# One block with one test of the fallback in place of three blocks, and a last tile stored in three parts

## The chip, the cores and the metric

The kernel runs on one core of one Trainium2 chip. The metric is the device time of one execution in microseconds (us). The median of three runs of the kernel before is 1074.47 us (1074.39 to 1074.82).

## What is computed

A complex gated linear attention, then two feed-forward layers. Cut to what matters:

```python
# B, H, S, D = 4, 8, 768, 48
mag = sqrt(a_re**2 + a_im**2); scale = minimum(mag, 0.999) / (mag + 1e-6)
for t in range(S):                       # for each batch and head, state D x D
    S_re, S_im = ar*S_re - ai*S_im + outer(k[t], v[t]), ar*S_im + ai*S_re
    y[t] = q[t] @ S_re
x = y.transpose(0, 2, 1, 3).reshape(3072, 384)
h = x @ moe_w_in;  x = maximum(0.01*h, h) @ moe_w_out          # 384 -> 2048 -> 384
h = x @ moe2_w_in; out = where(h > 0, h, exp(min(h, 0)) - 1) @ moe2_w_out
```

## The kernel before

The program has three parts, each a block of its own, one after the other. `fused` does all the work for usual inputs: attention in 24 chunks of 128 positions, and both layers in tiles of up to 512 tokens. Every product of the layers is three matmuls, of the high and low halves of the operands (`w_hi`, `w_lo`, `g_hi`, `g_lo`). A tile has 16 items (`FC`), one for each 128 of the 2048 inner features: `up(n)` makes `ph`, ACT and DVE make `gf`, `g_hi` and `g_lo` of it, and `down(n)` adds the item's share of the output to four accumulators in PSUM, `acc0`, `acc1`, `acc2` and `even` (`accs[3]`), one for each 128 tokens of a tile of the second layer, in that order. A loop over slots `a`, written out by hand, sets the order on each engine.

When a tile has ended, `result(T)` copies its accumulators to `res`, two on ACT and two on DVE, and SP stores `res` by one DMA (`store_out`, 768 KB for a tile of the second layer). The last tile is number 12 of 0 to 12, and it is finished in the last slot, after which no engine has anything else to do in `fused`. SP ends `fused` with a wait for all stores.

Within `fused`, in the middle of the run, DVE writes a flag `weak`: 1 when the gates are so small or large that this method isn't exact. `attention_any` and `mlps_any`, the second and third block, are the general path that computes everything again. SP, ACT and DVE of the second block, and SP, ACT, DVE and PE of the third, load the flag from SBUF into a register and, where it is 0, jump over the body. It is 0 for the inputs that are timed. At the end of every block all engines meet in a barrier: each drains, reports, and waits for the release. In the profile those rows have the line of the block's `with ExitStack()`: L70 for `fused`, L853 for `attention_any`, L975 for `mlps_any`. The lines of the tests are L875, L900 and L909 in the second block, L1061, L1120, L1189 and L1240 in the third.

Of the kernel before, what the change touches and what calls it, by code (L numbers as in the profile page):

```python
# [8 lines left out]
ALU = mybir.AluOpType  # L9
ACT = mybir.ActivationFunctionType  # L10

P = 128
# [12 lines left out]
def fused(nc, q, k, v, a_re, a_im, weights, out, hidden, weak):  # L25
# [44 lines left out]
    with ExitStack() as ctx:  # L70
# [5 lines left out]

        def sem(name):
            return ctx.enter_context(nc.semaphore(name))
# [66 lines left out]

        block = ctx.enter_context(nc.Block())


# [25 lines left out]
        def _(sp):  # L174
# [69 lines left out]

            load_gates(0)
# [3 lines left out]
            for a in range(SLOTS):  # L249
                if (m := chunk_at(a, 3)) is not None and m >= 1:  # L250
                    load_qk(m)
                if (n := weight_at(a + 1)) is not None:
                    load_weights(n)
                if (m := chunk_at(a, -2)) is not None and m >= 2:
                    load_gates(m)
                if (T := finished_at(a)) is not None:
                    if T < T1:
                        store_hidden(T)
                    else:
                        store_out(T)  # L260
# [8 lines left out]
        def _(act):  # L269
# [27 lines left out]
            def split_g(n):  # L297
# [4 lines left out]
                sc.copy(gs[0][:, n % 2, 0:size], gf[:, n % 2, 0:size]).then_inc(g_hi, 1)  # L302

# [98 lines left out]
            for a in range(SLOTS):  # L402
                if (m := chunk_at(a, 7)) is not None:
                    end_roots(m)
                if (T := finished_at(a)) is not None:
                    result(T)
# [24 lines left out]
                if (m := chunk_at(a, 11)) is not None:  # L431
                    channels_out(m, 0)


        @block.vector
        def _(dve):
# [27 lines left out]
            def split_g(n):  # L464
# [3 lines left out]
                                  ALU.subtract).then_inc(g_lo, 1)  # L468

# [138 lines left out]
            def verdict():  # L608
# [5 lines left out]
                step(vec.tensor_scalar(weak[:], flags[:], 0.5, None, ALU.is_lt))  # L614

            dve.wait_ge(const_ready, 8)
            for a in range(SLOTS):
                if (m := chunk_at(a, 6)) is not None:
                    decays(m)
                if (T := finished_at(a)) is not None:  # L620
                    result(T)
# [32 lines left out]
                if (m := chunk_at(a, 4)) is not None:  # L654
                    gains(m)

# [24 lines left out]
        def _(pe):  # L681
# [18 lines left out]
            def down(n):  # L700
# [8 lines left out]
                for m in range(TB if layer else KC):  # L709
                    for i, (hi, lo) in enumerate(PARTS):  # L710
# [3 lines left out]
                        ins = mm(o, lhs, rhs, start=j == 0 and i == 0, stop=j == FC - 1 and i == 2)  # L714
                ins.then_inc(f_used, 1)
# [126 lines left out]


def attention_any(nc, q, k, v, a_re, a_im, X, weak, scratch):


# [6 lines left out]
    with ExitStack() as ctx:  # L853
        def sb(name, shape, dt=F32):
            return ctx.enter_context(nc.sbuf_tensor(name, shape, dt))

        def sem(name):
            return ctx.enter_context(nc.semaphore(name))
# [12 lines left out]
        block = ctx.enter_context(nc.Block())  # L871

        @block.sync
        def _(sp):
            with sp.If(sp.value_load(weak[0:1, 0:1], min_val=0, max_val=1) > 0):  # L875
                sp.sem_inc(y_ready, 1)
                sp.sem_inc(y_stored, 16)
                with sp.Fori(0, B) as b:
                    with sp.Fori(0, CN) as c:
                        n = b * CN + c  # L880
                        sp.wait_ge(y_ready, n + 1)
                        for dst, src in ((ar, a_re), (ai, a_im), (qs, q), (ks, k)):
                            for h in range(H):
                                sp.dma_start(dst[h * R:(h + 1) * R, :, :],
                                             src[b, h, bass.ds(c * TC, TC), :].unsqueeze(0).broadcast_to([R, TC, D])) \
                                    .then_inc(loaded, 16)
                        for h in range(H):
                            sp.dma_start(vs[h * R:(h + 1) * R],
                                         v[b, h, bass.ds(c * TC, TC), :].rearrange("t (r e) -> r t e", e=ER)) \
                                .then_inc(loaded, 16)  # L890
                        sp.wait_ge(y_ready, n + 2)
                        sp.dma_start(scratch[:, bass.ds(n * TC, TC)].rearrange("(p e) t -> p e t", e=ER), y[:]) \
                            .then_inc(y_stored, 16)
                sp.wait_ge(y_stored, (B * CN + 1) * 16)
                sp.dma_start(X[:, :, :], scratch.rearrange("(c p) t -> p c t", p=P)).then_inc(x_back, 16)
                sp.wait_ge(x_back, 16)

        @block.scalar
        def _(act):
            with act.If(act.value_load(weak[0:1, 0:1], min_val=0, max_val=1) > 0):  # L900
                with act.Fori(0, B * CN) as n:
                    act.wait_ge(m2_ready, n + 1)
                    nc.scalar.activation(mag[:], m2[:], ACT.Sqrt).then_inc(mag_ready, 1)

        @block.vector
        def _(dve):
            vec = nc.vector
            NORM, STEP = 7, 8
            with dve.If(dve.value_load(weak[0:1, 0:1], min_val=0, max_val=1) > 0):  # L909
                dve.sem_inc(step_chain, 1)  # L910
                with dve.Fori(0, B) as b:
                    dve.wait_ge(step_chain, b * (S * STEP) + 1)
                    vec.memset(st[:], 0.0).then_inc(zeroed, 1)
                    with dve.Fori(0, CN) as c:
                        n = b * CN + c
                        dve.wait_ge(loaded, n * (16 * LOADS) + 16 * LOADS)
                        dve.wait_ge(zeroed, b + 1)
                        vec.tensor_tensor(gain[:], ar[:], ar[:], ALU.mult)
                        vec.tensor_tensor(mag[:], ai[:], ai[:], ALU.mult).then_inc(norm_chain, 1)
                        dve.wait_ge(norm_chain, n * NORM + 1)  # L920
                        vec.tensor_tensor(m2[:], gain[:], mag[:], ALU.add).then_inc(norm_chain, 1)
                        dve.wait_ge(norm_chain, n * NORM + 2)
                        vec.tensor_scalar(m2[:], m2[:], TINY, None, ALU.max).then_inc(m2_ready, 1)
                        dve.wait_ge(mag_ready, n + 1)
                        dve.wait_ge(y_stored, n * 16 + 16)
                        vec.tensor_scalar(gain[:], mag[:], MAG_EPS, None, ALU.add).then_inc(norm_chain, 1)
                        dve.wait_ge(norm_chain, n * NORM + 3)
                        vec.reciprocal(gain[:], gain[:]).then_inc(norm_chain, 1)
                        dve.wait_ge(norm_chain, n * NORM + 4)
                        vec.scalar_tensor_tensor(gain[:], mag[:], MAG_MAX, gain[:], ALU.min, ALU.mult) \  # L930
                            .then_inc(norm_chain, 1)
                        dve.wait_ge(norm_chain, n * NORM + 5)
                        vec.tensor_tensor(ar[:], ar[:], gain[:], ALU.mult).then_inc(norm_chain, 1)
                        vec.tensor_tensor(ai[:], ai[:], gain[:], ALU.mult).then_inc(norm_chain, 1)
                        with dve.Fori(0, TC) as i:
                            base = (n * TC + i) * STEP + 1

                            def row(x):

                                return x[:, bass.ds(i, 1), :].broadcast_to([P, 2 * ER, D])  # L940

                            def flat(x):
                                return x[:].rearrange("p r e d -> p (r e) d")

                            def chained(ins, m):
                                ins.then_inc(step_chain, 1)
                                dve.wait_ge(step_chain, base + m)

                            dve.wait_ge(norm_chain, n * NORM + NORM)
                            dve.wait_ge(step_chain, base)  # L950
                            vec.tensor_tensor(flat(t1), flat(st), row(ar), ALU.mult).then_inc(step_chain, 1)
                            vec.tensor_tensor(flat(t2), flat(st), row(ai), ALU.mult).then_inc(step_chain, 1)
                            vs_i = vs[:, bass.ds(i, 1), :].rearrange("p t e -> p (t e)")
                            chained(vec.tensor_tensor(kv[:], ks[:, bass.ds(i, 1), :].broadcast_to([P, ER, D]),
                                                      vs_i.unsqueeze(2).broadcast_to([P, ER, D]), ALU.mult), 3)
                            vec.tensor_tensor(st[:, 0], t1[:, 0], t2[:, 1], ALU.subtract).then_inc(step_chain, 1)
                            chained(vec.tensor_tensor(st[:, 1], t1[:, 1], t2[:, 0], ALU.add), 5)
                            chained(vec.tensor_tensor(st[:, 0], st[:, 0], kv[:], ALU.add), 6)
                            chained(vec.tensor_tensor(kv[:], st[:, 0],
# [317 lines left out]
```

## Time and profile before

| what | value |
|---|---|
| median of three runs | 1074.47 us |
| the profiled execution's own time | 1074.73 us |
| its span, first to last instruction | 1073.0 us |
| PE busy | 1024.8 us, 96% of the span |
| DVE, ACT busy | 681.4 us (64%), 582.9 us (54%) |
| mean granted TensorE clock | 0.985 of full speed |

The span is what the trace covers; 1.7 us of the execution's time lie outside it. Times in all views count from the span's start. Register, branch, semaphore and DMA-issuing instructions are rows of the engine's queue (SPq, ACTq, DVEq, PEldq) and not counted as busy.

### The profile page before, as it was taken

The page shows a single profiled execution, that of the slowest core. Times are in us where ns is not written, and L with a number is a line of the kernel's source. Part 1 is how long each engine was busy: PE and PEld are TensorE (multiplying, and loading weights), DVE is VectorE, ACT ScalarE, POOL GpSimd, SP SyncE. Part 2 cuts the span into 40 slices and gives each one's busy share as a digit, 9 for nine tenths or more (in the row PEclk, how much of TensorE's full clock was granted, in tenths as well). Part 3 has the DMA queues.
Part 4 walks back from the last instruction along what each step waited for, and adds up shares of the span by engine and source line. Part 5 has one row for each costly group of instructions (what it writes and reads, how often), then busy time and mean ns, then how long its engine had stood idle before and what let it go on. Part 6 is the DMA issues. An engine that isn't in the chain of part 4 may idle for free.

```text
span 1073.0 us, 18116 instructions
## 1 busy us (share of the span) xinstructions
PE 1024.8 (96%) x6966; PEld 917.2 (85%) x6966; DVE 681.4 (64%) x1326; ACT 582.9 (54%) x1095; POOL 2.8 (0%) x17
## 2 busy tenths in 40 slices
PE   1789999999999999999999999999999999999995
PEld 1578999998888888888888899999999999999995
DVE  5989988887677777777653366545445454444442
ACT  7878888776677667766542355323333233332321
POOL 1000000000000000000000000000000000000000
PEclk9869999999999999999999999999999999999998
DMA  6554433232223222421010054001010010100000
GB/s 114 123 117 112 75 68 59 40 70 43 38 38 68 38 46 45 74 38 23 7 32 1 26 166 127 29 1 60 1 59 1 1 60 1 60 1 1 30 1 32
DMA packets 176012, 51.56 MB, mean 48 GB/s; under 512 B 151472, under 2 KB 172080, under 8 KB 175920
## 3 DMA queue, kind: packets, MB, share of 16 engines
q1 hardware_dynamic: 175920, 50.35, 21.7%
q8 instruction: 56, 0.92, 0.4%
q14 instruction: 36, 0.29, 0.1%
HBM read 40.89 MB, written 9.44 MB: 47 GB/s over the span
## 4 chain that ended last, share of the span: by engine, by line
PE 90%; DVE 4%; ACT 3%; issue 1%; DMA 0%; POOL 0%; SPq 0%; DVEq 0%; POOLq 0%; ACTq 0%
PE ph L696 37%; PE acc L714 32%; PE even L714 5%; PE odd L802 2%; PE even L770 2%; PE odd L770 2%; PE even L762 2%; PE odd L762 2%; PE even L781 1%; PE chain L722 1%; PE even L790 1%; PE even L794 1%; PE even L785 1%; PE chain L746 1%; PE chain L736 1%
## 5 line engine op out<-in xcount | busy, mean ns | idle before, releaser
L696 PE MATMUL ph<-x_hi,w_hi 128*128 128x512 f32 (+2 forms) x624 | 239.5, 384 | 0.5 <-DVE x_lo L597 0.5
L467 DVE TENSOR_TENSOR g_lo<-gf,g_hi 128x512 fp32r<-128x512 f32 (+2 forms) x208 | 134.8, 648 | 165.7 <-ACT g_hi L302 165.7
L696 PE MATMUL ph<-x_hi,w_lo 128*128 128x512 f32 (+2 forms) x624 | 235.7, 378 | 0.0
L696 PE MATMUL ph<-x_lo,w_hi 128*128 128x512 f32 (+2 forms) x624 | 235.1, 377 | 0.0
L302 ACT CAST g_hi<-gf 128x512 fp32r<-128x512 f32 (+2 forms) x208 | 122.0, 586 | 171.4 <-PE even L714 128.3
L294 ACT ACTIVATE gx<-ph 128x512 f32<-128x512 f32 (+2 forms) x208 | 117.4, 565 | 141.0 <-PE ph L696 140.8
L696 PEld LDWEIGHTS ph<-x_hi,w_hi 128*128 128x128 f32 x624 | 117.8, 189 | 20.2 <-issue 5.4
L696 PEld LDWEIGHTS ph<-x_hi,w_lo 128*128 128x128 f32 x624 | 117.6, 188 | 19.7
L696 PEld LDWEIGHTS ph<-x_lo,w_hi 128*128 128x128 f32 x624 | 117.8, 189 | 15.5
L714 PE MATMUL acc<-g_hi,w_hi 128*128 128x512 f32 (+2 forms) x336 | 126.1, 375 | 0.6 <-DVE g_lo L467 0.6
L714 PE MATMUL acc<-g_hi,w_lo 128*128 128x512 f32 (+2 forms) x336 | 121.2, 361 | 0.0
L714 PE MATMUL acc<-g_lo,w_hi 128*128 128x512 f32 (+2 forms) x336 | 121.0, 360 | 0.0
L460 DVE TENSOR_SCALAR gx<-gx 128x512 f32<-128x512 f32 x96 | 41.1, 428 | 99.3 <-ACT gx L294 99.3
L714 PE MATMUL acc<-w_lo,g_hi 128*128 128x384 f32 x288 | 97.5, 338 | 0.0
L714 PE MATMUL acc<-w_hi,g_hi 128*128 128x384 f32 x288 | 97.2, 338 | 0.0
L714 PE MATMUL acc<-w_hi,g_lo 128*128 128x384 f32 x288 | 96.9, 336 | 0.0
L458 DVE TENSOR_TENSOR gf<-ph,gx 128x512 f32<-128x512 f32 (+2 forms) x112 | 68.2, 609 | 26.7 <-ACT gx L294 26.7
L714 PEld LDWEIGHTS acc<-g_hi,w_lo 128*128 128x128 f32 x336 | 63.3, 188 | 7.9
L714 PEld LDWEIGHTS acc<-g_hi,w_hi 128*128 128x128 f32 x336 | 63.5, 189 | 7.3 <-DVE g_lo L467 0.8
L714 PEld LDWEIGHTS acc<-g_lo,w_hi 128*128 128x128 f32 x336 | 63.5, 189 | 6.7
L462 DVE SCALAR_TENSOR_TENSOR gf<-ph,gx 128x512 f32<-128x512 f32 x96 | 66.4, 692 | 3.3
L276 ACT ACT_TABLE_LOAD x51 | 65.4, 1283 | 4.6 <-POOL endmin L677 3.7
(127 smaller groups left out, 1563.4 us busy)
## 6 DMA issues: line engine op xcount, KB each, us to landing
wraw<-in_moe_w_out SPq DMA_DIRECT2D x32, 192.0 KB
gate<-in_a_re SPq DMA_DIRECT2D x24, 192.0 KB, 3.1
gate<-in_a_im SPq DMA_DIRECT2D x24, 192.0 KB, 3.6
qk<-in_q SPq DMA_DIRECT2D x24, 192.0 KB, 3.0
qk<-in_k SPq DMA_DIRECT2D x24, 192.0 KB, 3.8
rot<-hidden SPq DMA_DIRECT2D x6, 768.0 KB, 5.9
out<-res SPq DMA_DIRECT2D x6, 768.0 KB, 4.3
vs<-in_v SPq DMA_DIRECT2D x24, 128.0 KB, 4.1
```

The lines of the kernel that those rows point to most:

```text
L276: act.preload_act_table_set(name)
L294: sc.activation(gx[:, n % 2, 0:size], ph[n % 2][:, 0:size], ACT.Exp if layer else ACT.Copy, scale=1.0 if layer else 0.01).then_inc(h_act, 1)
L302: sc.copy(gs[0][:, n % 2, 0:size], gf[:, n % 2, 0:size]).then_inc(g_hi, 1)
L458: vec.tensor_tensor(fb, hb, xb, ALU.max).then_inc(g_full, 1)
L460: vec.tensor_scalar(xb, xb, 1.0, -1.0, ALU.min, ALU.add).then_inc(e_ready, 1)
L462: vec.scalar_tensor_tensor(fb, hb, 0.0, xb, ALU.max, ALU.add).then_inc(g_full, 1)
L467: vec.tensor_tensor(gs[1][:, n % 2, 0:size], gf[:, n % 2, 0:size], gs[0][:, n % 2, 0:size].bitcast(F32), ALU.subtract).then_inc(g_lo, 1)
L696: ins = mm(ph[n % 2][:, 0:size], ws[hi][:, j, 0, kc * P:(kc + 1) * P], xs[lo][:, T % 2, kc, 0:size], start=i == 0, stop=i == KC * len(PART ...
L714: ins = mm(o, lhs, rhs, start=j == 0 and i == 0, stop=j == FC - 1 and i == 2)
L762: ins = tr(bank[0:D2, h * P:(h + 1) * P], rot[:, i, 4 * half + h].rearrange("p r d -> p (r d)"), ident[:])
L770: ins = mm(bank[:, (h % 4) * P:(h % 4 + 1) * P], kd[:, h], qd[:, h], start=True, stop=True)
L802: ins = mm(odd[0:D2, h * DP:(h + 1) * DP], rot[:, 1, h].rearrange("p r d -> p (r d)"), vs[:, m % 2, h], start=True, stop=True)
```

## The change

There is one block. `attention_any` and `mlps_any` no longer open a block; they return one function per engine with their body, and `fused` calls those after its own loop, inside one test per engine (`is_weak`). The test waits for a new semaphore `judged`, which DVE raises when it writes the flag in the middle of the run. Two further semaphores, `restart` and `x_there`, take the place of the barriers for the general path. All semaphores live for the whole program. The tensors of the general path still share memory with those of `fused`.

The last tile is no longer copied and stored as the others. PE raises `last_made` after the last matmul of each of the first three accumulators. ACT copies `acc0` at the first, then waits for the whole tile, copies `even`, and itself issues the store of that quarter (192 KB). DVE copies `acc1` and `acc2`, each as it is ready. SP stores the first quarter (192 KB) when ACT has copied it, and the second and third together (384 KB) when DVE has. SP's test stands behind these issues and ahead of its wait for the stores.

```diff
+        def is_weak(eng):
+            eng.wait_ge(judged, 1)
+            return eng.value_load(weak[0:1, 0:1], min_val=0, max_val=1) > 0
...
+            def store_last():
+                tok = tiles[-1][1]
+                sp.wait_ge(last_act, 1)
+                sp.dma_start(out[tok:tok + P, :], res[:, 0:E]).then_inc(stored, 16)
+                sp.wait_ge(last_dve, 2)
+                sp.dma_start(out[tok + P:tok + 3 * P, :].rearrange("(b p) d -> p b d", p=P),
+                             res[:, E:3 * E].rearrange("p (b d) -> p b d", d=E)).then_inc(stored, 16)
...
-            sp.wait_ge(stored, 16 * len(tiles))
+            with sp.If(is_weak(sp)):
+                sp.wait_ge(stored, 16 * (len(tiles) - 1 + 3))
+                sp.sem_inc(restart, 1)
+                attention[0](sp)
+                sp.sem_inc(x_there, 1)
+                mlps[0](sp)
+            sp.wait_ge(stored, 16 * (len(tiles) - 1 + 3))
...
+            def last_result():
+                act.wait_ge(stored, 16 * (len(tiles) - 1))
+                act.wait_ge(last_made, 1)
+                sc.copy(res[:, 0:E], accs[0][:, 0:E]).then_inc(last_act, 1)
+                act.wait_ge(f_used, ITEMS)
+                sc.copy(res[:, 3 * E:4 * E], accs[3][:, 0:E]).then_inc(last_act, 1)
+                tok = tiles[-1][1] + 3 * P
+                act.wait_ge(last_act, 2)
+                act.dma_start(out[tok:tok + P, :], res[:, 3 * E:4 * E]).then_inc(stored, 16)
...
+            with act.If(is_weak(act)):
+                act.wait_ge(restart, 1)
+                attention[1](act)
+                act.wait_ge(x_there, 1)
+                mlps[1](act)
...
+            def last_result():
+                dve.wait_ge(stored, 16 * (len(tiles) - 1))
+                for m in (1, 2):
+                    dve.wait_ge(last_made, m + 1)
+                    vec.tensor_copy(res[:, m * E:(m + 1) * E], accs[m][:, 0:E]).then_inc(last_dve, 1)
...
+                    if n == ITEMS - 1 and m < TB - 1:
+                        ins.then_inc(last_made, 1)
                 ins.then_inc(f_used, 1)
```

The end of ACT's own work, with the two tests that follow in the program before; each `UNCONDITIONAL_BRANCH` with a barrier ahead of it is the way from one block into the next:

```order
L311 COPY res<-acc 128x384 [waits stored,f_used]
L312 COPY res<-acc 128x384
L70 UNCONDITIONAL_BRANCH
L898 UNCONDITIONAL_BRANCH [waits barrier_Pool_Activation_PE_DVE_SP_release]
L900 TENSOR_LOAD weak
L900 ISA x2
L900 COMPARE_AND_BRANCH
L901 UNCONDITIONAL_BRANCH
```

The same place on ACT now; the row after the branch is the body of the general path:

```order
L324 COPY res<-acc 128x384 [waits last_made,stored]
L326 COPY res<-even 128x384 [waits f_used]
L329 DMA out<-res 128x384 [waits last_act]
L148 TENSOR_LOAD weak [waits judged]
L148 ISA x2
L464 COMPARE_AND_BRANCH
L948 UNCONDITIONAL_BRANCH [waits restart]
```

ACT has one load and one branch where it had two of each with barriers between, and its branch now jumps over 467 instructions, where those before jumped over 8 and 460 (repeats counted singly, from the branch to the end of the body).

The end of SP's own work before, where `out<-res` twice stands for the stores of the last two tiles:

```order
L242 DMA out<-res 128x4x384 [waits acc_dve,acc_act]
L236 DMA rot<-hidden 128x3x512 [waits x_lo,stored]
L242 DMA out<-res 128x4x384 [waits acc_dve,acc_act] x2
L70 UNCONDITIONAL_BRANCH [waits stored]
L873 UNCONDITIONAL_BRANCH [waits barrier_Pool_Activation_PE_DVE_SP_release]
L875 TENSOR_LOAD weak
L875 ISA x2
L875 COMPARE_AND_BRANCH
```

The same place on SP now:

```order
L243 DMA out<-res 128x4x384 [waits acc_dve,acc_act]
L249 DMA out<-res 128x384 [waits last_act]
L251 DMA out<-res 128x2x384 [waits last_dve]
L148 TENSOR_LOAD weak [waits judged]
L148 ISA x2
L276 COMPARE_AND_BRANCH
L927 UNCONDITIONAL_BRANCH [waits stored]
```

SP's load and branch have moved from behind the wait for the stores to ahead of it; the branch jumps over 130 instructions, those before over 60 and 72. On DVE one branch over 607 takes the place of two over 51 and 558. PE had one test and has one, over 2584 instructions in both; it now follows the last matmul with no barrier between.

## Rows read from the trace of the kernel before

**Rows 1.** The page: span, and busy time of each engine.

```profile
span 1073.0 us, 18116 instructions
PE 1024.8 (96%) x6966; PEld 917.2 (85%) x6966; DVE 681.4 (64%) x1326; ACT 582.9 (54%) x1095; POOL 2.8 (0%) x17
```

**Rows 2.** Timeline of the end: start us, duration us, engine, line, operation.

```profile
1059.34 0.33 PE L714 MATMUL acc<-w_lo,g_hi 128*128 128x384 f32 x1
...
1060.38 0.33 PE L714 MATMUL acc<-w_lo,g_hi 128*128 128x384 f32 x1
...
1060.90 0.34 PE L714 MATMUL even<-w_lo,g_hi 128*128 128x384 f32 x1
1061.28 0.48 ACT L311 COPY res<-acc 128x384 f32<-128x384 f32 x1 [3.49 <-PE even L714]
1061.28 0.56 DVE L478 COPY res<-acc 128x384 f32<-128x384 f32 x1 [2.76 <-PE even L714]
...
1061.75 0.55 DVE L479 COPY res<-even 128x384 f32<-128x384 f32 x1
1062.38 0.38 SPq L242 DMA_DIRECT2D out<-res  x1
```

**Rows 3.** Line L70, end of the first block: durations ns, first and last start.

```profile
L70 PEldq DRAIN  x1: 2667/2667/2667, 1058.6 to 1058.6; - x1
...
L70 SPq COMPARE_BRANCH  x1: 38/38/38, 1065.9 to 1065.9; - x1
...
L70 PEldq EVENT_SEMAPHORE  x1: 51/51/51, 1066.3 to 1066.3; - x1
```

**Rows 4.** Line L900, ACT's test in the second block.

```profile
L900 ACTq TENSOR_LOAD <-weak x1: 472/472/472, 1066.3 to 1066.3; - x1
...
L900 ACTq COMPARE_BRANCH  x1: 45/45/45, 1067.4 to 1067.4; - x1
```

**Rows 5.** Lines L1061, L1120, L1189 and L1240, the tests of the third block.

```profile
L1061 SPq COMPARE_BRANCH  x1: 53/53/53, 1068.5 to 1068.5; - x1
...
L1120 ACTq TENSOR_LOAD <-weak x1: 292/292/292, 1067.9 to 1067.9; - x1
...
L1120 ACTq COMPARE_BRANCH  x1: 45/45/45, 1068.5 to 1068.5; - x1
...
L1240 PEldq TENSOR_LOAD <-weak x1: 491/491/491, 1068.0 to 1068.0; - x1
...
L1240 PEldq COMPARE_BRANCH  x1: 3751/3751/3751, 1068.9 to 1068.9; - x1
```

**Rows 6.** Line L975, end of the third block.

```profile
L975 SPq DRAIN  x1: 7/7/7, 1068.7 to 1068.7; - x1
L975 ACTq DRAIN  x1: 80/80/80, 1071.4 to 1071.4; - x1
L975 DVEq DRAIN  x1: 56/56/56, 1071.4 to 1071.4; - x1
L975 PEldq DRAIN  x1: 68/68/68, 1072.7 to 1072.7; - x1
...
L975 PEldq EVENT_SEMAPHORE  x1: 51/51/51, 1072.9 to 1072.9; - x1
```

**Rows 7.** The page's DMA: an instruction queue (packets, MB, share); issues, KB, median us to landing.

```profile
q8 instruction: 56, 0.92, 0.4%
...
rot<-hidden SPq DMA_DIRECT2D x6, 768.0 KB, 5.9
...
hidden<-res SPq DMA_DIRECT2D x1, 384.0 KB, 3.0
```

**Rows 8.** Line L189, loads of 192 KB, landing.

```profile
DMA to landing us min/median/max: 2.7/3.4/4.7
```

**Rows 9.** Two stretches: busy us of each engine, granted clock, DMA.

```profile
46.90:67.40 20.50, 17.14 (x130) 14.93 (x130) 16.81 (x34) 14.93 (x27) 0.00 (x0) 0.50 0.60 134
...
90.00:1060.00 970.00, 967.12 (x6503) 867.03 (x6502) 611.09 (x1178) 510.59 (x957) 0.00 (x0) 1.00 0.19 41
```

More of the change, by code:

```diff
@@ L655, in _ @@
                     gains(m)
+            with dve.If(is_weak(dve)):
+                dve.wait_ge(restart, 1)
+                attention[2](dve)
+                dve.wait_ge(x_there, 1)
+                mlps[2](dve)
         @block.gpsimd
@@ L841, in _, with attention_any @@
                     down(n)
-def attention_any(nc, q, k, v, a_re, a_im, X, weak, scratch):
+            with pe.If(is_weak(pe)):
+                pe.wait_ge(x_there, 1)
+                mlps[3](pe)
+def attention_any(nc, sem, q, k, v, a_re, a_im, X, scratch):
     B, H, S, D = q.shape
@@ L870, in attention_any, with on_sp @@
         LOADS = 5 * H
[L871 to L886, printed above, removed]
+        def on_sp(sp):
+            sp.sem_inc(y_ready, 1)
+            sp.sem_inc(y_stored, 16)
+            with sp.Fori(0, B) as b:
+                with sp.Fori(0, CN) as c:
+                    n = b * CN + c
+                    sp.wait_ge(y_ready, n + 1)
+                    for dst, src in ((ar, a_re), (ai, a_im), (qs, q), (ks, k)):
@@ L892, in _ @@
[L892 to L903, printed above, removed]
@@ L905, in _ @@
-        @block.vector
-        def _(dve):
+                    for h in range(H):
+                        sp.dma_start(vs[h * R:(h + 1) * R],
+                                     v[b, h, bass.ds(c * TC, TC), :].rearrange("t (r e) -> r t e", e=ER)) \
+                            .then_inc(loaded, 16)
+                    sp.wait_ge(y_ready, n + 2)
+                    sp.dma_start(scratch[:, bass.ds(n * TC, TC)].rearrange("(p e) t -> p e t", e=ER), y[:]) \
+                        .then_inc(y_stored, 16)
@@ L907, in _, with on_act, on_dve @@
+            sp.wait_ge(y_stored, (B * CN + 1) * 16)
+            sp.dma_start(X[:, :, :], scratch.rearrange("(c p) t -> p c t", p=P)).then_inc(x_back, 16)
+            sp.wait_ge(x_back, 16)
+        def on_act(act):
+            with act.Fori(0, B * CN) as n:
+                act.wait_ge(m2_ready, n + 1)
+                nc.scalar.activation(mag[:], m2[:], ACT.Sqrt).then_inc(mag_ready, 1)
+        def on_dve(dve):
             vec = nc.vector
             NORM, STEP = 7, 8
[L909 to L959, printed above, removed]
[L960 to L964 removed]
@@ L969, in mlps_any @@
+    return on_sp, on_act, on_dve
+def mlps_any(nc, sem_any, weights, X, out):
     N, D = out.shape
@@ L1118, in tile, with on_dve @@
                         split_x(*nxt, 1 - r, j - XSTEP)
-            with act.If(act.value_load(weak[0:1, 0:1], min_val=0, max_val=1) > 0):
-                for kc in range(KC):
-                    split_x(0, 0, 0, 0, kc)
-                for j in range(WS):
-                    split_w(0, j)
-                tiles(act, tile)
-                split_g(2 * TILES - 1, FC - 1)
-                result(1, 2 * TILES - 1, (TILES - 1) * TOK)
-        @block.vector
-        def _(dve):
+            for kc in range(KC):
+                split_x(0, 0, 0, 0, kc)
+            for j in range(WS):
+                split_w(0, j)
+            tiles(act, tile)
+            split_g(2 * TILES - 1, FC - 1)
+            result(1, 2 * TILES - 1, (TILES - 1) * TOK)
+        def on_dve(dve):
             vec = nc.vector
@@ L1187, in tile, with on_pe @@
                         split_x(*nxt, 1 - r, j - XSTEP)
-            with dve.If(dve.value_load(weak[0:1, 0:1], min_val=0, max_val=1) > 0):
-                for kc in range(KC):
-                    split_x(0, 0, 0, 0, kc)
-                for j in range(WS):
-                    split_w(0, j)
-                tiles(dve, tile)
-                split_g(2 * TILES - 1, FC - 1)
-                result(1, 2 * TILES - 1, (TILES - 1) * TOK)
-        @block.tensor
-        def _(pe):
+            for kc in range(KC):
+                split_x(0, 0, 0, 0, kc)
+            for j in range(WS):
+                split_w(0, j)
+            tiles(dve, tile)
+            split_g(2 * TILES - 1, FC - 1)
+            result(1, 2 * TILES - 1, (TILES - 1) * TOK)
+        def on_pe(pe):
             PARTS = ((0, 0), (0, 1), (1, 0))
@@ L1238, in tile @@
                     down(layer, T, j)
-            with pe.If(pe.value_load(weak[0:1, 0:1], min_val=0, max_val=1) > 0):
-                for j in range(AHEAD):
-                    up(0, 0, 0, j)
-                tiles(pe, tile)
+            for j in range(AHEAD):
+                up(0, 0, 0, j)
+            tiles(pe, tile)
+    return on_sp, on_act, on_dve, on_pe
 def program(nc, q, k, v, a_re, a_im, moe_w_in, moe_w_out, moe2_w_in, moe2_w_out, out):
```

140 lines of the change are left out of this document (93 added, 47 removed).

## The prediction

> **What bounds the kernel now.** I read the page first: PE is busy 96% of the span [rows 1], and the chain of work that ended last runs through PE nearly throughout. Of the work that PE does, the change touches nothing: the same matmuls stand in the same order, some with one more semaphore to raise. What the change can move is what lies behind the last matmul, so I went to the timeline of the end. The last matmul ends at 1060.90 + 0.34 = 1061.24 [rows 2], and the span ends at 1073.0 [rows 1]: 11.8 us in which PE does no matmul. They fall into three pieces.
>
> Copies and store. Both engines start to copy at 1061.28 and DVE ends at 1061.75 + 0.55 = 1062.30; SP issues the 768 KB store at 1062.38 [rows 2], and its branch behind the wait for it comes at 1065.9 [rows 3]. So the store landed 3.5 us after its issue, and this piece is 4.7 us.
>
> First barrier and second block. The release of the first barrier reaches the last engine at 1066.3 [rows 3], 0.4 after the store. ACT loads the flag at 1066.3 and branches at 1067.4 [rows 4], and at 1067.9 the third block's load begins [rows 5]: 1.6 us for a block in which nothing is done.
>
> Third block. The load begins at 1067.9 and the branches come at 1068.5 (SP, ACT) and 1068.9 (PE) [rows 5]. What matters is how long each then takes to reach the drain at the end: SP is there at 1068.7, 0.2 after its branch, ACT only at 1071.4, 2.9 after its own, DVE with it, and PE at 1072.7, 3.8 after [rows 6]; PE's branch itself is shown with 3751 ns [rows 5]. SP jumps over 72 instructions, ACT over 460, DVE over 558, PE over 2584. So a long jump costs some 3 to 4 us, a short one 0.2, and the span ends 0.3 after the last engine's drain [rows 6]. All of it stands behind the store, in series.
>
> **The change part by part, and the sum.** I follow each engine in the new order until it is at the one drain left.
>
> PE. Its queue had nothing more to hand out at 1058.6, when its drain began and waited 2.7 us for the matmuls [rows 3]. With no barrier in between the test comes there: load to branch 0.9 (1068.0 to 1068.9), then 3.8 for the jump [rows 5, 6], which gives 1063.3. If the load should wait for the matmuls, it starts at 1061.3 and PE is at its drain at 1066.0. I take the first: the queue's rows run ahead of the engine's in rows 3. The three new semaphore raises on matmuls I cost at nothing; `f_used` is raised by the same kind of matmul on every item, and PE is busy 967.12 of 970 us there [rows 9].
>
> DVE. The third quarter's last matmul ends at 1060.38 + 0.33 = 1060.71 [rows 2], so the copy of `acc2` starts at 1060.75 and ends at 1061.3. The first of DVE's copies begins two quarters of matmuls (0.5 us each) earlier than now and is off every path. Test (0.6 to 1.1, below) and jump (ACT's 2.9, since the two drained together) after 1060.8: drain at 1064.3 to 1064.8.
>
> SP. It issues the first quarter early, at about 1060.3, and the middle half at 1061.4, each 0.38; at 1061.8 it tests. Its branch comes by 1062.9 at the latest. If the jump over 130 instructions costs what that over 72 did, 0.2, SP waits for the stores from 1063.1 on. If it costs as PE's, 3.8, SP is there at 1066.6.
>
> ACT. The copy of `acc0` is done when the last matmul ends; that of `even` starts at 1061.28 and takes 0.48 as the copy in rows 2, to 1061.76. From DVE's end to SP's issue there are 0.08 us in rows 2; the same here puts ACT's own store at 1061.84, and 0.38 for the issue gives 1062.2. Nothing but the test is queued behind it. The test has two prices in the trace: 1.1 us from load to branch in the second block [rows 4], 0.6 in the third [rows 5]. I take 0.9, between them: branch at 1063.1. The jump over 467 instructions is nearest to ACT's own over 460: 2.9. ACT is at its drain at 1066.0.
>
> The stores. ACT's quarter is issued last, at 1061.84. No store of 192 KB is in the trace. From below stands the quickest load of that size, 2.7 [rows 8], from above the 3.5 that the 768 KB store took; the one store of 384 KB took 3.0 [rows 7]. I take 3.0: it lands at 1064.8, and by the bounds at 1064.5 to 1065.3. Splitting thus brings the last landing 1.1 us forward (from 1065.9), of which 0.5 comes from the issue and 0.6 from the size.
>
> A page of the Trainium skill speaks against the second part of that: "DMA: Bandwidth & Descriptors", in its anatomy of one DMA, gives about 2.0 us fixed for a DMA however small, and its rules for kernel authors say that spreading DMAs over several issuing engines saves only issue time, since they share the same 16 DMA engines. Read so, the half and the quarter, issued within 0.5 us of each other, land together as one larger store would, at 1061.84 + 3.5 = 1065.3 instead of 1064.8; the time stays, since the stores aren't last in it, but the first rival below loses half of its advance. The trace's rows of 384 and 768 KB (3.0 and 3.5) agree that most of a landing doesn't depend on size.
>
> The end. ACT is last at 1066.0, then come the stores (1064.8), DVE, SP and PE. From the last drain to the span's end it is 0.3 [rows 6]: 1066.3. That is 6.7 us less than 1073.0. The profiled execution took 1074.73, and so 1068.0 by this sum; it was 0.26 above the median, which I subtract as well: 1074.47 - 6.7 = **1067.8 us**. The parts of the 6.7: 1.6 for the second block, 0.4 for the barrier between the first and it, and 4.7 by which the third block's test and jump now run beside the stores, only ACT's standing out behind them.
>
> **The rivals.**
>
> The stores end it. If ACT's jump is quicker than before (three engines fetched at once there, and now each alone) or its test takes 0.6, the landing decides: 1064.5 to 1065.3, and from the branch behind the store to the release it is 0.4 [rows 3], so that the span ends at 1064.9 to 1065.7. That saves 7.3 to 8.1, 7.7 in the middle: 1066.8 us. For it speaks that jumps of near length differ without a visible reason; against it that ACT must be done 1.1 us sooner than its row says. Chance 0.22.
>
> The jumps are dearer. ACT's branch falls at 1063.1, while the stores stream, and code comes by DMA too: the page has an instruction queue of 56 packets beside the data [rows 7]. And SP's jump is longer than any that was cheap here. At PE's price of 3.8 ACT ends at 1066.9 and SP at 1066.6: 1067.2 for the span, 1068.7 us; with another us of contention 1069.7. The trace's three long jumps ran when the last store had landed, so it shows nothing for or against. The Trainium skill, "Runtime: NRT & Kernel Launch", on instruction fetch mechanics, says that a taken branch whose target isn't in the window of two pages, 256 instructions each, has to wait for a DMA fetch of the target page. The trace agrees where it can be read: 0.2 us over 72 instructions, 2.8 to 3.8 over 460 and more. By that page merging the tests can't make ACT's jump cheap, and SP's is cheap or not by where the pages lie. Chance 0.22.
>
> A store on ACT's queue lands late. Nothing in the trace was issued from there. The slowest kind of landing in it is 5.9 in the median [rows 7]; so late, ACT's quarter would be there at 1067.7, the span end at 1068.1, and the time be 1069.6 us. Chance 0.04.
>
> Slower. In the first part the granted clock was half for 20.5 us (46.90 to 67.40) and full from 90 to 1060 [rows 9]. If the program's new layout brought a second such stretch upon the dense part, where PE works without a pause, it would cost half its length, 10.2 us, against 6.7 saved: 1078.0 us. It decides from 13 us of additional half clock on. Nothing but PE's own work before that place is seen to set it, and that work doesn't change. Chance 0.02.
>
> The change saves nothing. If the jumps still came behind the stores, as they would if the loads of the flag waited for the whole engine queue of SP, the sum would be store 1064.8, test and jump 0.9 + 3.8, last 0.3: 1069.8 for the span, 1071.3 us, still 0.3% faster. To be within 0.2% (2.15 us, about what a measurement of this kernel tells from none) two such delays would have to meet. Chance 0.02.
>
> **How the numbers follow.** My forecast (ACT's jump last, 1067.3 to 1068.4) has 0.48. Together with the first two rivals it has 0.92. The range goes from 1066.4, the earliest landing with the profile's scatter of 0.3, to 1069.4, most of the dearer jumps; what lies outside is the late store, part of the contention and the two last rivals, some 0.12. Faster by over 0.2% is everything except the last two: 0.96; within 0.2% 0.02; slower 0.02.
>
> **What would show it.** In the profile after: the three lines of barriers become one; PE's branch row starts before 1060 and lies beside its matmuls; ACT's drain comes 2.9 us after its branch and is the last of all, about 1.2 us after the stores' landing, and SP stands waiting for it; the first 1060 us are as before. I am wrong if SP's branch row or PE's load waits, if ACT's drain comes before the landing, or if the copies of the last tile don't start half a us apart.

## The result, and the profile after

The changed kernel takes 1069.55 us (median of 10 runs, 1068.72 to 1071.47). The kernel before, timed 10 times in all, takes 1073.87 (1070.72 to 1074.82). The ratio is 0.9965, with a 95% interval of 0.9955 to 0.9976: 2.6 to 4.8 us faster. The profiled execution of after took 1069.76, its span is 1068.0; that of before was 5.0 us longer in both. The forecast was 1067.8 with a range from 1066.4 to 1069.4: the right direction, 1.75 us too low, and 0.15 us outside the range. Part of the distance is the base that it subtracts from: the first three runs of before had a median of 1074.47, all ten have 1073.87. Against the ten the change gives 4.3 us by the medians and 3.8 by the ratio, where 6.7 was forecast.

The head of the page after, for [rows 1]:

```profile
span 1068.0 us, 18083 instructions
PE 1024.9 (96%) x6966; PEld 917.3 (86%) x6966; DVE 681.1 (64%) x1326; ACT 583.1 (55%) x1095; POOL 2.8 (0%) x17
```

PE's work is the same to 0.1 us. The timeline of the end, for [rows 2]:

```profile
1060.32 0.35 SPq L249 DMA_DIRECT2D out<-res  x1
1060.35 1.02 DVE L510 COPY res<-acc 128x384 f32<-128x384 f32 x2 [1.79 <-PE acc L765]
...
1060.94 0.34 PE L765 MATMUL even<-w_lo,g_hi 128*128 128x384 f32 x1
1061.32 0.48 ACT L326 COPY res<-even 128x384 f32<-128x384 f32 x1 [1.03 <-PE even L765]
1061.40 0.81 SPq L251 DMA_DIRECT2D out<-res  x1
1061.83 0.38 ACTq L329 DMA_DIRECT2D out<-res  x1
```

The last matmul ends at 1061.28 (before 1061.24), so all that the change gave lies behind it: 6.8 us to the end of the span, where before had 11.7. The copies and issues start within 0.05 us of where the sum put them; only SP's middle store took 0.81 to issue instead of 0.38. Asked for its DMA, the trace gives for each of the three stores the KB and the us from issue to landing:

```profile
out<-res SPq DMA_DIRECT2D x1, 384.0 KB, 3.3
out<-res SPq DMA_DIRECT2D x1, 192.0 KB, 2.9
out<-res ACTq DMA_DIRECT2D x1, 192.0 KB, 3.8
```

The last of them, on ACT's queue, was forecast with 3.0.

The one test per engine, line L148, and the branches, which stand on a line of their own for each engine (L896 PE, L702 DVE, L276 SP, L464 ACT), for [rows 4, 5]:

```profile
L148 PEldq TENSOR_LOAD <-weak x1: 493/493/493, 1058.7 to 1058.7; - x1
...
L148 ACTq TENSOR_LOAD <-weak x1: 487/487/487, 1062.2 to 1062.2; - x1
```

```profile
L896 PEldq COMPARE_BRANCH  x1: 3708/3708/3708, 1059.5 to 1059.5; - x1
...
L702 DVEq COMPARE_BRANCH  x1: 72/72/72, 1061.9 to 1061.9; - x1
...
L464 ACTq COMPARE_BRANCH  x1: 54/54/54, 1063.3 to 1063.3; - x1
```

And the one end of a block that is left, line L70, for [rows 3, 6]:

```profile
L70 PEldq DRAIN  x1: 68/68/68, 1063.3 to 1063.3; - x1
L70 DVEq DRAIN  x1: 61/61/61, 1065.5 to 1065.5; - x1
L70 SPq COMPARE_BRANCH  x1: 38/38/38, 1065.7 to 1065.7; - x1
L70 SPq DRAIN  x1: 13/13/13, 1065.8 to 1065.8; - x1
L70 ACTq DRAIN  x1: 81/81/81, 1067.7 to 1067.7; - x1
```

Read the two together. PE loads the flag while its matmuls run and is at its drain at 1063.3, as forecast. DVE's jump took 1061.9 to 1065.5, 3.6 us (forecast 2.9). SP stands behind its wait for the stores at 1065.7. ACT, last as forecast, branched at 1063.3 (forecast 1063.1) and drained at 1067.7: its jump took 4.4 us, not 2.9. SP waited for it, 2.1 us:

```profile
SPq L70 <- DMA out<-res: 2.5, 1, 2.5
SPq L70 <- PEq L70: 2.1, 1, 2.1
```

(In this view the barrier's end is put down to PEq; by the rows above the last one there was ACT.)

### The profile page after: what moved, and what is told of

It is laid out like the page before. It is cut to its first block, busy times and chain, and to the rows that moved or that the text cites. A ratio compares the mean times of both kernels' runs of the same rounds, so it can differ in the third digit from the quotient of the medians.

```text
span 1068.0 us, 18083 instructions
## 1 busy us (share of the span) xinstructions
PE 1024.9 (96%) x6966; PEld 917.3 (86%) x6966; DVE 681.1 (64%) x1326; ACT 583.1 (55%) x1095; POOL 2.8 (0%) x17
## 4 chain that ended last, share of the span: by engine, by line
PE 90%; DVE 5%; ACT 3%; issue 1%; POOL 0%; POOLq 0%; DVEq 0%; ACTq 0%
PE ph L747 37%; PE acc L765 32%; PE even L765 5%; PE odd L855 3%; PE even L823 2%; PE odd L823 2%; PE even L815 2%; PE odd L815 2%; PE even L834 1%; PE chain L775 1%; PE even L843 1%; PE chain L799 1%; PE even L847 1%; PE even L838 1%; PE chain L789 1%
```

## The experiments

Two numbers are read from each profile, since they don't depend on the first 1060 us: ACT's jump, from its branch to its drain, and the tail, from the end of the last matmul to the end of the span. Branches and drains are shown to 0.1 us, so a jump is read to 0.1. Each kernel has one profile, so how much a jump scatters from one execution to the next isn't measured. Two pairs give an idea: ACT's jump over the same 460 instructions took 2.9 in before and 2.6 in e9, and 4.4 in both after and e2. Differences of 0.3 us are therefore not taken as shown. All edits are to the changed kernel unless said otherwise.

**e1_act_waits.**

```diff
+            act.wait_ge(stored, 16 * (len(tiles) - 1 + 3))
             with act.If(is_weak(act)):
```

> The changed kernel, but ACT waits until all stores have landed before it loads the flag and jumps. In the changed kernel ACT's jump over 467 instructions took 4.4 us (branch 1063.3, drain 1067.7) while the stores streamed; over 460 before, with no data under way, 2.9. Contention theory (the code that the jump needs comes over DMA engines that the stores keep busy): the jump takes 2.9 again, so ACT tests from 1065.7, branches at 1066.6 and drains at 1069.5; the span is about 1069.8. Layout theory (the new code, or where its pages lie, makes this jump dearer): the jump takes 4.4 again and the span is about 1071.3.

ACT's branch came at 1067.5, its drain at 1070.5: 3.0 us; tail 7.9, one time of 1072.6 us. The layout alone doesn't make the jump dear: the same code but for one wait, tested 4 us later, is as cheap as before the change. It doesn't yet say what was gone by then, since besides the stores the jumps of PE, DVE and SP were over or nearly so too.

**e2_dve_short.**

```diff
             with dve.If(is_weak(dve)):
                 dve.wait_ge(restart, 1)
-                attention[2](dve)
-                dve.wait_ge(x_there, 1)
-                mlps[2](dve)
```

> The changed kernel without DVE's body of the general path (the general path is incomplete; the flag is 0, so nothing of it runs), so that DVE jumps over a few instructions and fetches nothing while ACT does. If the stores slow ACT's jump, it still takes about 4.4 us and the span stays near 1068.0. If it is DVE's fetch 1.4 us earlier that holds ACT's up, the jump falls to about 2.9 and the span to 1066.5. DVE drains before 1062.5 in both.

DVE drained 0.2 us after its branch. ACT's jump took 4.4 (1062.4 to 1066.8); tail 6.7. DVE's fetch isn't it.

**e3_act_leaves_early.** `last_result` on ACT is gone; DVE copies four quarters (`range(TB)`, the last behind `f_used`), SP stores 1, 2 and 1 of them.

```diff
+                for lo, hi in ((0, 1), (1, 3), (3, 4)):
+                    sp.wait_ge(last_dve, hi)
+                    sp.dma_start(out[tok + lo * P:tok + hi * P, :].rearrange("(b p) d -> p b d", p=P),
+                                 res[:, lo * E:hi * E].rearrange("p (b d) -> p b d", d=E)).then_inc(stored, 16)
```

> The changed kernel, but ACT takes no part in the last tile: DVE copies all four quarters, SP issues all three stores, and ACT tests and jumps right after its last cast, at about 1057.3, while PE works and no data moves. Contention theory: ACT's jump takes 2.9 us and it drains at about 1061.2; layout theory: 4.4, drain at 1062.7. In both it is off the path. Then DVE decides: its last copy starts at 1061.3, its branch comes at 1062.3, and its jump of 3.6 ends at 1065.9, or at 1066.5 if it is slowed like ACT's; the stores land at about 1065.8. Span 1066.2 to 1066.8, 1.2 to 1.8 us under the changed kernel.

ACT's jump took 2.4 (1056.5 to 1058.9). The DMA of that stretch is one packet of code:

```profile
q14 instruction: 1, 0.01, 1.0%
```

DVE ended the span, at 1064.5 behind SP at 1064.1; tail 5.0. Ratio to before 0.9940 (0.9927 to 0.9953).

**e4_hint.** `far_if` is the same test and branch written out, so that the branch can name a place at which a prefetch hint stands.

```diff
+        def expect_jump(eng, a):
+            if a == SLOTS - 30:
+                hinted[eng.engine] = eng.mark_branch_hint_location()
...
+            br = eng.br_eq(flag, 0, f"general_{n}_end", f"general_{n}_body")
+            if eng.engine in hinted:
+                br.branch_hint(hinted[eng.engine])
```

> The changed kernel with a prefetch hint on ACT and DVE, 30 slots ahead of the end, which names the branch over the general path and its target. If the jump's price is the fetch of the code at its target, both jumps fall to 0.2 us or little more, ACT drains at 1063.6 and DVE at 1062.2, and the stores decide: landing about 1065.6, span about 1066.0, 2 us under the changed kernel. If the price is something else (a flush of the queue, the barrier's own code), the jumps stay at 3.6 and 4.4 and the span at 1068.0. If the hint takes away the fetch of the code that follows in sequence, an engine stalls before the branch and the last tile's copies start later than 1061.3.

DVE's jump fell to about 0.6 us (branch 1059.0, drain 1059.7), so its price was the fetch of the code at the target. ACT's took 3.8; tail 6.2; 0.9958 (0.9944 to 0.9973). The copies started in time.

**e5_hint_early.** The hints stand 100 slots ahead, on ACT, DVE and (in the first slot) SP.

> The changed kernel with prefetch hints 100 slots ahead of the end on ACT and DVE, and in the first slot on SP. With hints 30 slots ahead DVE's jump fell from 3.6 to 0.6 us, ACT's only from 4.4 to 3.8. If ACT's hint merely came too late, its jump is now 0.2 to 0.7 too, so are those of DVE and SP, and the stores' landing is last: from the end of the last matmul to the end of the span about 4.6 us, where the changed kernel has 6.8 and the first 11.7. If hints don't work on ACT, its jump stays near 3.8 and this stays at 6.2.

DVE 0.6, but ACT 3.8 again (1063.4 to 1067.2) and tail 6.2: it was not a matter of slots ahead. SP's branch behind the stores came 5.4 behind the last matmul, a us later than in the changed kernel. It isn't SP's hint: in e4, where SP has none, it came at 1063.8, 5.4 behind too. In both the store on ACT's queue took 4.8 us to land, where after had 3.8; why, stays open. 0.9945 (0.9927 to 0.9963).

**e7_no_last_store.** Leaves out the three stores of the last tile and the waits for them.

> The changed kernel without the three stores of the last tile (its 512 rows of the output aren't written); the tests and jumps stand where they stood. Contention with the stores: ACT's jump takes 2.5 to 3.0 us instead of 4.4, DVE's 2.8 instead of 3.6. If the jump is slow because of where it stands or of the other engines' fetches, it takes 4.4 as before.

ACT's jump took 4.1:

```profile
L458 ACTq COMPARE_BRANCH  x1: 45/45/45, 1062.2 to 1062.2; - x1
```

```profile
L70 SPq COMPARE_BRANCH  x1: 38/38/38, 1062.1 to 1062.1; - x1
L70 DVEq DRAIN  x1: 61/61/61, 1064.3 to 1064.3; - x1
L70 ACTq DRAIN  x1: 80/80/80, 1066.3 to 1066.3; - x1
```

My theory of contention with the stores fell here: they are worth 0.3 of the 1.5 us at most. DVE's jump was 3.3 (1061.0 to 1064.3), not the 2.8 expected. The run settles another point. SP's branch stood at 1061.6 and SP was through its jump and the wait behind it at 1062.1: the jump over 130 instructions is cheap, as the sum had it.

**e8_sp_stores_all.** ACT issues nothing; SP stores the last quarter as a third DMA.

> The changed kernel with ACT's quarter stored by SP as a third DMA; ACT copies as before and issues nothing. If any store under way slows a jump, ACT's branch comes 0.4 us earlier and its jump still takes about 4.4 us; 6.4 behind the last matmul. If it is ACT's own DMA just ahead of the jump, it falls to about 2.9, and DVE's or the landing is last, about 5.0. SP's middle store, issued in 0.81 us with ACT's issue beside it and in 0.38 for four quarters before, takes about 0.4 to issue if the two issues hinder each other, 0.8 if not.

ACT branched at 1060.8 and drained at 1066.0, 5.2 us, the dearest jump of all; tail 6.6. So ACT's own DMA isn't the cause. Seen from the last matmul's end the branch came 0.9 us earlier than in the changed kernel, not the 0.4 expected, and the tail is only 0.2 shorter, as if something had to finish first.

**e9_split_only.** The kernel before, three blocks, with `last_made`, `last_result` and `store_last` of the change alone.

> The kernel before with its three blocks, and only the last tile copied and stored in three parts from two queues. The prediction gave this part 1.1 us: from the last matmul's end to SP's branch behind the stores 3.6 instead of 4.7. In the changed kernel that branch came 4.4 behind it; if that was the fetches' traffic beside the stores, it is 3.6 to 3.9 here, where no jump lies beside them; if three small stores take that long by themselves, 4.4, and the part is worth 0.3. The end lies 7.0 behind the branch as before.

```profile
1062.20 0.34 PE L746 MATMUL even<-w_lo,g_hi 128*128 128x384 f32 x1
1062.57 0.48 ACT L319 COPY res<-even 128x384 f32<-128x384 f32 x1 [1.03 <-PE even L746]
1062.65 0.37 SPq L250 DMA_DIRECT2D out<-res  x1
1063.08 0.38 ACTq L322 DMA_DIRECT2D out<-res  x1
```

SP's branch behind the stores came at 1065.7, 3.1 behind the last matmul, where before had 4.7: with nothing beside them the three stores bring 1.6 us, more than forecast. Tail 10.4, 1.3 less than before; PE's jump was 0.2 longer; ratio 0.9983 (0.9971 to 0.9996). The stores landed 2.5, 1.9 and 2.6 us after their issues:

```profile
out<-res SPq DMA_DIRECT2D x1, 384.0 KB, 2.5
out<-res SPq DMA_DIRECT2D x1, 192.0 KB, 1.9
out<-res ACTq DMA_DIRECT2D x1, 192.0 KB, 2.6
```

In the changed kernel the same stores needed 4.4 behind the last matmul. What it has beside them and e9 hasn't is tests and jumps, so these cost the stores 1.3.

**e6_leave_and_hint.** e3 with the hints of e5.

> ACT takes no part in the last tile and tests and jumps right after its last cast (which brought the part behind the last matmul from 6.8 to 5.0 us, DVE's jump of 3.8 being last), and ACT, DVE and SP have early hints. If DVE's jump falls to 0.6 and SP's isn't seen, the landing of the last quarter decides, about 3.4 us after its issue at 0.7 behind the last matmul: 4.5 us behind the last matmul in all. Against the changed kernel 2.2 us, to about 1067.0 us as a median of runs whose first 1060 us differ by 1 or 2.

ACT's hinted jump took 0.5 (1054.1 to 1054.6), DVE's 0.6, SP's landing was last, tail 4.9. The hint works on ACT when its branch stands a few instructions earlier in its code than in e5 (without the last tile's copies and store ACT has 4 rows fewer) and is reached before PE's jump. 0.9948 (0.9934 to 0.9961).

That suggested the place in the code. The Trainium skill, "Runtime: NRT & Kernel Launch", instruction fetch mechanics, gives a window of two pages of 256 instructions, filled in sequence. It gives 16 KB for a page, and in this trace that is the size of the packets on instruction queue q8 (57 packets, 0.93 MB in the page of the profile after), which is PE's: with PE's far jump taken out it has 55. The packets on the other one, q14, are of 8 KB (35 packets, 0.29 MB). If ACT's branch stands just behind the start of a page, the fetch of the next page has just been asked for when the jump needs another. The other suspect was PE, whose fetches had been there in all dear cases.

**e10_pe_short.** PE's branch has no body to jump over.

```diff
             with pe.If(is_weak(pe)):
                 pe.wait_ge(x_there, 1)
-                mlps[3](pe)
```

> The changed kernel without PE's body of the general path (the general path is incomplete; it doesn't run), so that PE jumps over nothing and fetches no far code. Without the last stores ACT's jump still took 4.1 us, and without DVE's far jump 4.35, so neither is its cause. If PE's fetches are (its next block comes over the queue of 16 KB packets about 1 us after its jump, beside ACT's fetch), ACT's jump is 2.5 to 3.0 here. If ACT's branch stands just behind the start of a block of code, so that the fetch of the block in sequence goes ahead of the one at the target, it stays at 4.1 to 4.4. PE drains by 1061.5 in both.

ACT's jump: 3.3 (1060.6 to 1063.9), between the two expectations, tail 6.0; but its test, load to branch, took 1.4 instead of 1.1. The trace shows what PE's fetch does to another. In e2, where DVE fetches nothing, the last packet of code on q14 before ACT's drain starts at 1064.0, 0.3 us after one of PE's on q8, and is under way for 5.9% of 16 engines times 1.5 us, which is 1.4 us (window 1064.0 to 1065.5):

```profile
q14 instruction: 1, 0.01, 5.9%
```

In after and e7 one took 1.5 and 1.7 in the same way. In e10, e13 and e14, where PE fetches nothing then, none takes over 0.7 us, and e3's took 0.4 (1.0% of 16 engines in 2.4 us). SP's middle store was issued in 0.37, as in e9, where PE doesn't jump beside it either.

**e11_act_pad.**

```diff
+                if SLOTS - 18 <= a < SLOTS - 2:
+                    for _ in range(4):
+                        act.sem_inc(padding, 1)
```

> The changed kernel with 64 more instructions on ACT (semaphore increments that nobody waits for, four in each of 16 slots of the last two tiles, where ACT is idle 1.4 us at a time), so that ACT's branch stands 64 instructions further on in the code. Block theory: the branch no longer stands right behind the start of a block, the block in sequence has long been fetched, and the jump takes 2.5 to 3.2 us; the end comes 5.3 to 5.8 us behind the last matmul instead of 6.8. If the cause is what other engines fetch, it stays at 4.1 to 4.5 and 6.8.

64 instructions that do nothing make the jump 3.4 (1064.2 to 1067.6), the test 0.8 and the tail 5.4: 1.4 us less. The trace bears the theory out in one point. From 1010 to 1063 us the trace of after has no packet on q14. The same stretch here, 1011 to 1064, has one:

```profile
q14 instruction: 1, 0.01, 0.0%
```

It starts at 1030.2, and e12 and e13, the other two kernels with the 64 instructions, have one at 1028.5 and 1028.6; no kernel without them has one between 1011 us and the last tile's end. Between ACT's branch and its drain there are 4 here and 5 in after. So the 64 instructions moved a fetch from beside the jump to 34 us ahead of it. They also moved the place that is jumped to by 64; that this costs nothing wasn't tested.

**e12_pad_and_hint.** e11 with hints on ACT and DVE.

> The same 64 instructions on ACT, and prefetch hints on ACT and DVE 100 slots ahead. Hints took DVE's jump to 0.6 us, and ACT's to 0.5 when it left before the last tile, but only to 3.8 at its place in the changed kernel. Block theory: the hint is acted on when the block of the branch is entered, which lay too near; with 64 more instructions ahead the target is fetched in time and ACT's jump takes 0.5 us. The stores' landing is then last: 4.6 to 5.2 behind the last matmul. If hints fail on ACT for another reason, its jump stays near 3.8 and the end at 6.2.

The two branches, then the end of the block:

```profile
L161 DVEq COMPARE_BRANCH  x1: 84/84/84, 1061.5 to 1061.5; - x1
L161 ACTq COMPARE_BRANCH  x1: 72/72/72, 1063.1 to 1063.1; - x1
```

```profile
L71 DVEq DRAIN  x1: 58/58/58, 1062.1 to 1062.1; - x1
...
L71 SPq COMPARE_BRANCH  x1: 38/38/38, 1064.5 to 1064.5; - x1
...
L71 ACTq DRAIN  x1: 81/81/81, 1063.6 to 1063.6; - x1
```

ACT's jump is 0.5 us, where the same hint at the unpadded place gave 3.8, and the stores are last. Its last matmul started at 1060.49:

```profile
1060.49 0.34 PE L793 MATMUL even<-w_lo,g_hi 128*128 128x384 f32 x1
```

The tail is 4.1 us, less than the 4.6 expected at best; 1066.71 us in the median of 5 runs, ratio 0.9931 (0.9918 to 0.9945). That is 0.5 to 0.8% faster than before, and the interval lies below that of the changed kernel (0.9955 to 0.9976), as e3's does; by times it is not resolved from e3 and e6.

**e13_pad_pe_short** (e11 and e10 together) and **e14_no_store_pe_short** (e7 and e10 together).

> The changed kernel with the 64 more instructions on ACT and without PE's body of the general path (incomplete; it doesn't run). If the place of ACT's branch in its block and PE's fetches are separate causes, each worth about 1.1 us, ACT's jump takes 2.3 to 2.7 us here; its test takes 0.75, load to branch. If they are one cause seen twice (PE's fetch only delays the block in sequence that ACT has just asked for), it takes 3.2 to 3.4 as with either alone. Less than 3.0 speaks for two causes.

> The changed kernel without the three stores of the last tile (512 rows of the output aren't written) and without PE's body of the general path; ACT's branch stands where it stood in the block. With neither store nor PE's fetch under way, what is left above 2.5 us is the block in sequence that goes ahead: 3.0 to 3.3 if it costs its 0.3 to 0.8 us of fetching, and the test from load to branch stays at 1.0 or more. If it takes 2.5, the place in the block costs only where a fetch is slow.

The jumps took 2.9 (1062.7 to 1065.6) and 3.2 (1064.5 to 1067.7). By the bound set (under 3.0) that is two causes that overlap: 1.0 and 1.1 singly, 1.5 together. But the bound was passed by 0.1 us in one profile each, and the expectation of 2.3 to 2.7 was missed, so the experiment alone doesn't separate two causes from one. The packets do better: the early one on q14 goes with the 64 instructions, the long one with PE's fetch.

All jumps of ACT, in us:

| kernel | branch to drain | tail |
|---|---|---|
| before, last block [rows 5, 6] | 2.9 | 11.7 |
| e9, last block | 2.6 | 10.4 |
| e3, ACT ahead of the others | 2.4 | 5.0 |
| e1, after the others | 3.0 | 7.9 |
| after | 4.4 | 6.8 |
| e2 no far jump on DVE | 4.4 | 6.7 |
| e7 no stores | 4.1 | 6.0 |
| e8 ACT issues no store | 5.2 | 6.6 |
| e10 no far jump on PE | 3.3 | 6.0 |
| e11 64 more instructions | 3.4 | 5.4 |
| e13 both | 2.9 | 5.3 |
| e14 no stores, no far jump on PE | 3.2 | 5.1 |
| e4, e5 hinted | 3.8, 3.8 | 6.2, 6.2 |
| e6, e12 hinted, early or padded | 0.5, 0.5 | 4.9, 4.1 |

## Why the prediction missed

Its structure held. All that was saved lies behind the last matmul; the second block, the barrier and PE's jump went off the path; ACT's drain came last, and the stores next. The order in which the engines arrive was right, and so were their branches, to 0.2 us.

The step that failed is "The jump over 467 instructions is nearest to ACT's own over 460: 2.9." It took 4.4, and 1.5 of the 1.7 us by which the span was missed (1068.0 against 1066.3) are this term; the other 0.2 is ACT's test, 1.1 instead of the 0.9 taken. DVE's jump was taken from the same row, at 2.9, and took 3.6; its drain at 1065.5 is 0.7 past the forecast's latest, hidden behind ACT. The number of instructions was the wrong likeness. What the runs show in its place: a jump out of the fetched code costs the fetch, 2.4 us when nothing else fetches (e3), and more when PE's far jump lies just ahead of it (e10: 1.1 less without; one packet of code takes 1.4 to 1.7 us beside PE's fetch in after, e2 and e7, and 0.7 at most in e10, e13 and e14) and when the branch stands at a certain place in its own code (e11: 1.0 less at 64 instructions further on, with one packet fetched 34 us earlier). That this place is the start of a page of code is argued, from that packet, from the page of the Trainium skill named at e6, and from the hints (3.8 us at one place, 0.5 with the branch a few instructions ahead of it, and 0.5 with it 64 behind); no profile row shows where a page begins. The case ahead, e6, is also the one without PE's fetch. That the jump in e8 took 5.2 is left over. Before the change ACT came to its jump out of a barrier, at another place and ahead of PE's.

The rival "The jumps are dearer" is what happened, at 4.4 rather than its 3.8, but for another reason than it gave first. It named the stores' stream, worth 0.3 for ACT (e7; 0.1 without PE's jump, e14 against e10). For DVE, whose branch stands nearer to the stores' issues, it is worth 0.3 and, without PE's jump, 0.9 (3.9 in e10, 3.0 in e14). Its chance of 0.22 was low: the only rows for the price came from engines in another neighbourhood, and the change moved exactly that.

The stores: forecast 1064.8, with bounds of 1064.5 and 1065.3; measured 1065.7 at SP's branch, some 0.9 late. ACT's store took 3.8 to land instead of 3.0, and the quickest load of its size was no bound from below, since in e9 it took 2.6 and SP's first quarter 1.9. The split is worth more than its 1.1 (1.6 in e9), but the tests and jumps beside it take 1.3 back. The sentences of the Trainium skill, "DMA: Bandwidth & Descriptors", that the prediction sets against itself, a fixed cost and 16 DMA engines shared by all queues, would have had the last landing 3.5 us after ACT's issue. Its fixed cost is given for DMAs issued from GpSimd, which none of these is. With no jump beside, e9 has 2.6, sooner than it says. This term was hidden by ACT.

The range was too narrow at the top for a second reason. "The profile's scatter of 0.3" was taken from three runs, and the lower bound of 1066.4 is the earliest landing (1064.9, 8.1 saved) without it. Ten runs of before spread over 4.1 us, and in 16 profiles of programs with the same matmuls the last matmul started anywhere from 1057.1 (e6) to 1062.6 (e14), while the tails kept to their kernel. A stretch, 47 to 80 us, of before and of e6, from which it might come:

```profile
47.00:80.00 33.00, 27.55 (x205) 24.70 (x205) 28.56 (x63) 25.50 (x48) 0.00 (x0) 0.64 0.53 119
```

```profile
47.00:80.00 33.00, 25.72 (x234) 23.45 (x233) 30.80 (x66) 27.48 (x53) 0.00 (x0) 0.84 0.53 120
```

The mean granted clock in it was 0.64 and 0.84, means of stretches at the full 2.4 GHz and at the lower level of 1.2, and e6 got through 234 matmuls where before did 205. But after had 0.74 and started its last matmul as late as before, so the clock there isn't the whole of it; the rest is open. A scatter of this size is enough for medians of 10 runs to say 4.3 us (the ratio 3.8) where the two tails say 4.9.

The rival on the other side, a second stretch of lower clock in the dense part, was not seen in any run: from 90 to 1050 us all 16 profiles have the full clock. The store on ACT's queue did land late, but not by as much as that rival had it: 3.8 us after its issue here and 4.8 in e4 and e5, against 5.9.

## What to carry to other kernels

Work at the end that depends on nothing, such as a test that is always false, belongs beside the last stores, and best before the last results on an engine that can be spared (e3). Price a far jump by who else fetches code just then, not by its length, and look for the row in which the engine stands alone; a hint well ahead takes most of the price away, 3.6 to 0.6 us on DVE, but at one place in ACT's code it did not (3.8), so look at the jump in the profile afterwards. Where a gain of some us is to be measured against a front that scatters by as much, compare the stretch behind a fixed point in two profiles, not medians.

## What was not expected of the hardware

- The far jump over the same body took ACT 0.5 us with a hint (e12), 2.4 without and ahead of the others (e3), and 5.2 in e8.
- 64 idle semaphore increments on ACT made the tail 1.4 us shorter (e11), and hints with them 2.7 (e12).
- SP's issue of the same 384 KB store took 0.37 us with no far jump on PE beside it (e9, e10, e13), and 0.79 to 0.92 with one in after, e2, e4, e5 and e11. The first quarter's took 0.35 in all of these. With PE's jump too it was 0.37 in e8, 0.46 in e1 and 0.49 in e12, so PE's jump alone doesn't set it.
- With tests and jumps beside them the three stores were home 4.4 us behind the last matmul in after and 5.4 in e4 and e5, where e9 has 3.1; without the stores the jumps were 0.1 to 0.9 us shorter (e7 against after, e14 against e10).
